# Ten pairs' q and k transposed in 32x32 blocks on VectorE, a third slot for the narrow h, and a new order of stages

**Profiler page.** The page is one execution under the profiler, slowest core; times in us unless marked ns, Lnnn a source line. Parts: engine busy times, 40 slices in busy tenths (PEclk is TensorE's granted clock), DMA queues, the critical chain, the costliest instruction groups (busy, mean ns, idle before and its releaser), DMA issues.

```text
span 802.6 us, 15132 instructions
## 1 busy us (share of the span) xinstructions
PE 791.8 (99%) x6020; PEld 706.7 (88%) x6020; DVE 440.0 (55%) x832; ACT 295.0 (37%) x851; POOL 273.8 (34%) x363
## 2 busy tenths in 40 slices
PE   8999999999999999999999999999999999999997
PEld 7779899999999998887888988888889899898996
DVE  6888876463854457475312231313138976486663
ACT  5757543463345212322311221222124433344332
POOL 3895873577355662220200731432401400000000
PEclk9999999999999999999999999999999999999999
DMA  8874422244050121012060110020100010200102
GB/s 179 224 189 120 92 61 50 67 93 93 16 133 19 49 85 53 1 44 88 2 220 3 34 58 8 1 66 0 66 1 1 2 53 1 66 1 2 53 1 66
DMA packets 79086, 47.36 MB, mean 59 GB/s; under 512 B 60176, under 2 KB 69416, under 8 KB 79016
## 3 DMA queue, kind: packets, MB, share of 16 engines
q1 hardware_dynamic: 77160, 42.01, 19.8%
q10 hardware_dynamic: 1856, 4.39, 1.5%
HBM read 37.99 MB, written 8.40 MB: 58 GB/s over the span
## 4 chain that ended last, share of the span: by engine, by line
PE 89%; POOL 5%; DMA 2%; DVE 1%; ACT 1%; issue 1%; SPq 0%; DVEq 0%; POOLq 0%; ACTq 0%
PE banks L919 17%; PE banks L898 17%; PE banks L1016 13%; PE banks L1033 12%; PE banks L860 7%; PE banks L876 7%; PE banks L819 4%; PE banks L688 2%; PE banks L761 2%; PE banks L788 1%; PE banks L674 1%; PE banks L721 1%; PE banks L745 1%; PE banks L707 1%; PE banks L733 1%
## 5 line engine op out<-in xcount | busy, mean ns | idle before, releaser
L1463 DVE SCALAR_TENSOR_TENSOR hw<-banks,hw 128x512 fp32r<-128x512 f32 (+1 forms) x40 | 25.5, 638 | 143.0 <-ACT hw L1160 143.0
L898 PE MATMUL banks<-unw,w1bH 128*128 128x512 f32 (+1 forms) x320 | 90.7, 368 | 0.0
L919 PE MATMUL banks<-hw,w2bH 128*128 128x512 f32 (+1 forms) x320 | 90.7, 368 | 0.0
L1160 ACT ACTIVATE hw<-banks 128x512 fp32r<-128x512 f32 (+1 forms) x40 | 22.2, 555 | 148.7 <-PE banks L898 148.6
L1016 PE MATMUL banks<-x2H,wiL 128*128 128x288 f32 x256 | 75.4, 295 | 0.0
L1016 PE MATMUL banks<-x2L,wiH 128*128 128x288 f32 x256 | 75.4, 295 | 0.0
L1016 PE MATMUL banks<-x2H,wiH 128*128 128x288 f32 x256 | 75.4, 294 | 0.0
L1821 POOL TENSOR_TENSOR accw<-accw,rstd_bc 128x512 f32<-128x512 f32 (+1 forms) x20 | 23.2, 1184 | 130.7 <-DVE accw L1480 50.5
L898 PEld LDWEIGHTS banks<-unw,w1bH 128*128 128x128 f32 x320 | 58.1, 189 | 10.0
L919 PEld LDWEIGHTS banks<-hw,w2bH 128*128 128x128 f32 x320 | 58.0, 189 | 10.0
L898 PE MATMUL banks<-unw,w1bL 128*128 128x512 f32 (+1 forms) x160 | 58.9, 368 | 0.0
(11 more groups left out here) (200 smaller groups left out, 2086.3 us busy)
## 6 DMA issues: line engine op xcount, KB each, us to landing
qk_in<-in_q SPq DMA_DIRECT2D x32, 144.0 KB, 3.9
qk_in<-in_k SPq DMA_DIRECT2D x32, 144.0 KB, 3.2
v_grp<-in_v SPq DMA_DIRECT2D x16, 288.0 KB
v_win<-in_v SPq DMA_DIRECT2D x32, 122.5 KB
out<-ostage SPq DMA_DIRECT2D x15, 256.0 KB, 2.4
accw<-acc_dram SPq DMA_DIRECT2D x7, 512.0 KB, 4.3
w1araw<-in_moe_w_ch SPq DMA_DIRECT2D x4, 512.0 KB, 5.7
w2araw<-in_moe_w_ch SPq DMA_DIRECT2D x4, 512.0 KB, 5.5
```

What stands on the lines that cost most here:

```text
L898: last = nc.tensor.matmul(wide_bank(m)[:, width(k)], w[wp][:, t, P * m:P * m + P], unw[:, SLOT[t], xp, width(k)], start=(t == 0 and i == 0 ...
L919: last = nc.tensor.matmul(acc_bank(d)[:, width(k)], w[wp][:, m, P * d:P * d + P], h_wide(p)[:, m % 2, xp, width(k)], start=(m == 0 and i = ...
L1160: nc.scalar.activation(h_wide(p)[:, m % 2, 0, cols], wide_bank(m)[:, cols], ACT.Relu).then_inc(hwH_ok, 1)
L1463: nc.vector.scalar_tensor_tensor(h[:, m % 2, 1, cols], wide_bank(m)[:, cols], 0.0, h[:, m % 2, 0, cols].bitcast(F32), ALU.max, ALU.subtrac ...
```

**Starting point.**

| what | before |
|---|---|
| time, median of 3 runs | 805.23 us (805.18 to 805.32) |
| span of the profiled execution | 802.6 us |
| TensorE, matmul busy | 791.8 us (99%), 6020 instructions |
| TensorE, weight load busy | 706.7 us (88%) |
| VectorE busy | 440.0 us (55%) |
| ScalarE busy | 295.0 us (37%) |
| GpSimd busy | 273.8 us (34%) |
| DMA packets | 79086, of them 60176 under 512 bytes, 47.36 MB |
| load of q, of k: 32 issues each, 144 KB | median 3.9 us and 3.2 us from issue to landing |
| share of the chain that ended last | PE 89%, POOL 5%, DMA 2% |

**Task.**

```python
# q, k, v: (4, 8, 576, 64); x: (4, 576, 512)
q_d, k_d, v_d = means over groups of 4 rows of q, k, v
out_up = repeat(softmax(q_d @ k_d.T / 8) @ v_d, 4, axis=2)
scores = where(abs(i - j) < 4, q @ k.T / 8, -1e9)
out_local = softmax(scores) @ v
x = heads side by side of (out_up + out_local)
u = x + real(fft(fft(x, axis=1), axis=2))
un = (u - mean(u)) / sqrt(var(u) + 1e-6)          # over the 512 features
x = u + maximum(un @ w_ch1, 0) @ w_ch2            # w_ch1: (512, 2048)
h = maximum(x @ w_in, 0)                          # w_in: (512, 1024)
conv_out = convolution of h along the sequence with conv_w, width 3
out = (h * sigmoid(conv_out)) @ w_out
```

**Change tried.** Pairs 0 to 5 go as before, but for the scale of 1/8, which moves from the copy of q to the mask and the pooled softmax. For pairs 6 to 15 q and k are loaded in blocks of 32 tokens by 32 features, by four DMAs of 32 partitions each, into a buffer that lies where `qk_in` lay, and one VectorE instruction for q and one for k transposes all blocks straight into `qkT`. TensorE's transposes, ScalarE's copy of q and VectorE's copy of k fall away for these pairs. `PLAN` is in another order throughout (two of its lines are shown on either side). The narrow `h` has three slots, and `contract` reads from the same ones.

```diff
...
-    top_d.9 flip_q.10 mask.9.1 contract.1.2 keep_q.10 top_l.9.0 top_l.9.1 exp_l.9.0 pool_q.10 split.1.3 flip_k.10
+    mask.9.0 load_k.11 pool_k.10 pooled.8 keep_q.10 weigh.8.0 contract.1.2 mask.9.1 keep_up.8 pool_q.10
...
     PQ = 8
+    FT = 6
 
...
     k_v = k.rearrange("b (c two) (t p) d -> (b c) two p t d", two=2, p=QT)
+    SQ = 32
+    BLOCKS = P // SQ
+    q_s = q.rearrange("b (c two) (j p) d -> (b c) two p j d", two=2, p=SQ)
+    k_s = k.rearrange("b (c two) (j p) d -> (b c) two p j d", two=2, p=SQ)
     v_v = v.rearrange("b (c two) s d -> (b c) s two d", two=2)
...
 
+        qk_at = top[0]
         qk_in = sb("qk_in", [QT, 2, NT, 2, Dh])
+        qk_blk = [nc.alloc_sbuf_tensor_at(f"qk_blk{w}", [P, S], F32, offset=qk_at + w * 4 * NT * 2 * Dh) for w in range(2)]
         v_win = [sb(f"v_win{u}", [KW, NL, 2, Dh]) for u in range(2)]
...
         assert scratch_end + 4 * FH <= nc.sbuf_usable_end
+        h_extra = [sb(f"h_extra{n}", [P, CT], F32R) for n in "HL"]
 
...
 
+        def h_tile(part, q, m):
+            slot = (MA * q + m) % 3
+            return h_extra[part][:] if slot == 2 else (hH, hL)[part][:, slot, :]
+
         def halves(which):
...
         vw_loaded = [sem(f"vw_loaded{u}") for u in range(2)]
+        q_landed, k_landed = sem("q_landed"), sem("k_landed")
         consts_set = sem("consts_set")
...
 
+        def landed(n):
+            return 16 * BLOCKS * (n + 1 - FT)
+
         def wide(k):
...
         def _(sp):
...
             def load_q(n):
+                if n >= FT:
+                    if n > FT:
+                        sp.wait_ge(q_kept, n)
+                    else:
+                        sp.wait_ge(q_flipped, n)
+                    for i in range(BLOCKS):
+                        sp.dma_start(square_rows(0, i), squares(q_s, n, i)).then_inc(q_landed, 16)
+                    return
                 at_least(sp, q_flipped, n)
...
             def load_k(n):
+                if n >= FT:
+                    if n > FT:
+                        sp.wait_ge(k_kept, n)
+                    else:
+                        sp.wait_ge(k_flipped, n)
+                    for i in range(BLOCKS):
+                        sp.dma_start(square_rows(1, i), squares(k_s, n, i)).then_inc(k_landed, 16)
+                    return
                 at_least(sp, k_flipped, n)
...
                     sp.dma_start(qk_in[:, 1, :, h, :], k_v[n][h]).then_inc(k_loaded, 16)
+
+            def square_rows(which, i):
+                return qk_blk[which][SQ * i:SQ * i + SQ, :].rearrange("p (j a) -> p j a", a=SQ)
+
+            def squares(src, n, i):
+                h, part = divmod(i, 2)
+                return src[n][h][:, :, SQ * part:SQ * part + SQ]
 
             def load_vg(n):
...
             def flip_p(n, g):
...
                 pe.wait_ge(l_normed, 2 * n + g + 1)
-                if n + 1 < NP:
+                if n + 1 < FT:
                     pe.wait_ge(k_kept, n + 2)
                 else:
-                    pe.wait_ge(pd_kept, n)
+                    at_least(pe, pd_kept, n)
                 for j in range(4):
...
                         last = nc.tensor.matmul(bank[1 + d // 2][:, CT * (d % 2):CT * (d % 2) + CT],
-                                                w[wp][:, m, P * d:P * d + P], (hH, hL)[xp][:, m % 2, :],
+                                                w[wp][:, m, P * d:P * d + P], h_tile(xp, q, m),
                                                 start=(m == 0 and i == 0 and d % 2 == 0),
...
             for name, *args in PLAN:
-                if name == "flip_q":
+                if name == "flip_q" and args[0] < FT:
                     flip_q(*args)
-                elif name == "flip_k":
+                elif name == "flip_k" and args[0] < FT:
                     flip_k(*args)
...
                 at_least(act, q_pooled, n)
-                nc.scalar.mul(halves(0), T[:, :, 0:HS], SCALE).then_inc(q_kept, 1)
+                nc.scalar.copy(halves(0), T[:, :, 0:HS]).then_inc(q_kept, 1)
 
             def exp_d(n):
...
                     last = nc.scalar.activation(probd[n % 2][:, i], pooled_scores(n)[:, i], ACT.Exp,
-                                                bias=ntop_d[n % 2][:, i:i + 1], scale=1.0 / FACTOR**2,
+                                                bias=ntop_d[n % 2][:, i:i + 1], scale=SCALE / FACTOR**2,
                                                 accum_out=sums[n % 2][:, NL + i, 0:1])
...
             def relu(q, m):
                 act.wait_ge(h_full, MA * q + m + 1)
-                nc.scalar.activation(hH[:, m % 2, :], bank[0][:, 0:CT], ACT.Relu).then_inc(hH_ok, 1)
+                nc.scalar.activation(h_tile(0, q, m), bank[0][:, 0:CT], ACT.Relu).then_inc(hH_ok, 1)
 
             def square(b):
...
             for name, *args in PLAN:
-                if name == "keep_q":
+                if name == "keep_q" and args[0] < FT:
                     keep_q(*args)
...
         def _(dve):
 
+            def square_q(n):
+                dve.wait_ge(q_landed, landed(n))
+                dve.wait_ge(scored, 2 * n)
+                dve.wait_ge(q_pooled, n)
+                nc.vector.transpose(qkT[:, 0, :], qk_blk[0][:]).then_inc(q_kept, 1)
+
+            def square_k(n):
+                dve.wait_ge(k_landed, landed(n))
+                dve.wait_ge(scored, 2 * n)
+                dve.wait_ge(k_pooled, n)
+                nc.vector.transpose(qkT[:, 1, :], qk_blk[1][:]).then_inc(k_kept, 1)
+
             def keep_k(n):
...
                 dve.wait_ge(scored, 2 * n + g + 1)
-                nc.vector.tensor_tensor(prob[n % 2][:, group(g)].rearrange("p t k -> p (t k)"),
-                                        SC[:, g, 0:KW * len(TILES[g])],
-                                        band[:, group(g)].rearrange("p t k -> p (t k)"), ALU.add).then_inc(masked, 1)
+                nc.vector.scalar_tensor_tensor(prob[n % 2][:, group(g)].rearrange("p t k -> p (t k)"),
+                                               SC[:, g, 0:KW * len(TILES[g])], SCALE,
+                                               band[:, group(g)].rearrange("p t k -> p (t k)"),
+                                               ALU.mult, ALU.add).then_inc(masked, 1)
 
             def top_d(n):
...
                 dve.wait_ge(d_topped, n + 1)
-                nc.vector.tensor_scalar(ntop_d[n % 2][:], pooled_tops(n), -1.0 / FACTOR**2, None,
+                nc.vector.tensor_scalar(ntop_d[n % 2][:], pooled_tops(n), -SCALE / FACTOR**2, None,
                                         ALU.mult).then_inc(d_negated, 1)
...
             def top_l(n, g):
...
             def split_h(q, m):
                 dve.wait_ge(hH_ok, MA * q + m + 1)
-                nc.vector.scalar_tensor_tensor(hL[:, m % 2, :], bank[0][:, 0:CT], 0.0,
-                                               hH[:, m % 2, :].bitcast(F32), ALU.max, ALU.subtract).then_inc(hL_ok, 1)
+                nc.vector.scalar_tensor_tensor(h_tile(1, q, m), bank[0][:, 0:CT], 0.0,
+                                               h_tile(0, q, m).bitcast(F32), ALU.max, ALU.subtract).then_inc(hL_ok, 1)
 
             def keep_acc(q):
...
             for name, *args in PLAN:
-                if name == "keep_k":
+                if name == "keep_k" and args[0] < FT:
                     keep_k(*args)
+                elif name == "keep_k":
+                    square_k(*args)
+                elif name == "keep_q" and args[0] >= FT:
+                    square_q(*args)
                 elif name == "pool_k":
...
                 elif name == "pool_q" and args[0] < PQ:
```

More of the change, by code:

```diff
@@ L92 @@
[L92 to L106, removed]
@@ L187 @@
-    contract.4.7 round_w.0.2 low_w.0.1 low_w.0.2 wmeans.1.1 round_w.0.3 low_w.0.3 keep_acc.4 expand_w.0.0
-    centre_w1.1.1 store_acc.4 expand_w.0.1 relu_w.0.0 split_w.0.0 centre_w1.1.2 contract_w.0.0 centre_w1.1.3
-    relu_w.0.1 round_w1.1.0 split_w.0.1 low_w1.1.0 sum.0.0 expand_w.0.2 means.0.0 relu_w.0.2 contract_w.0.1 centre.0.0
-    split_w.0.2 means.0.1 expand_w.0.3 centre.0.1 square.0 contract_w.0.2 relu_w.0.3 round_w1.1.1 split_w.0.3 sum.0.1
-    expand_w.0.4 low_w1.1.1 vars.0 relu_w.0.4 contract_w.0.3 sum.1.0 split_w.0.4 means.1.0 expand_w.0.5 means.1.1
@@ L197 @@
-    contract_w.1.1 relu_w.1.2 split_w.1.2 low_w2.1.0 expand_w.1.3 sum.2.1 vars.2 relu_w.1.3 contract_w.1.2 sum.3.0
-    means.3.0 expand_w.1.4 centre.3.0 split_w.1.3 means.3.1 relu_w.1.4 contract_w.1.3 split_w.1.4 centre.3.1
-    low_w2.1.1 square.3 expand_w.1.5 contract_w.1.4 relu_w.1.5 split_w.1.5 sum.3.1 expand_w.1.6 vars.3 relu_w.1.6
-    round_w2.1.2 contract_w.1.5 var_eps split_w.1.6 root round_w2.1.3 rstd expand_w.1.7 round_w1.1.3 low_w2.1.2
-    low_w1.1.3 flip_rstd contract_w.1.6 relu_w.1.7 keep_rstd low_w2.1.3 store_rstd split_w.1.7
+    load_q.0 warm.9 load_k.0 load_vg.0 load_c.0 warm.3 load_c.1 flip_q.0 warm.3 load_q.1 keep_q.0 pool_q.0
@@ new lines @@
```

(118 more changed lines are left out.)

88 lines of the change are left out of this document (removed).

**Outcome.** New time over old: 1.012, so slower.

The changed kernel took 814.53 us (median of 4 runs, 813.71 to 817.97) where the kernel before took 805.22 us: a ratio of 1.012, 95% interval 1.0097 to 1.0143. The forecast was 793 us. The profiled execution has a span of 811.6 us, 9.0 us more than before.

A forecast was written before the change was run, and what follows sets the result against it. TensorE was taken to bound the kernel where the change acts, 80 to 200 us. Removed transposes, 9.4 + 4.1 = 13.5 us, took 805.2 to 791.7 us; with 1 us allowed for new waits, 793 us was predicted, range 788 to 800.

The forecast's parts named there:

- The new order can cost or give a few us ... I allow 1 us of new waits.: First 80 us, where most of TensorE's gaps were said to lie: reordered stages cost or give a few us; 1 us allowed.
- The clock was taken as full: TensorE from 80 to 200 us: busy for 119.29 of 120 us at full granted clock; no clock loss was included.
- 13.5 us of work taken from the engine that is the path.: TensorE loses 120 of 192 q and k transposes, about 0.113 us each: 9.4 us behind 95 us plus 4.1 us before.
- VectorE and ScalarE have room.: From 80 to 200 us: VectorE, little more than half busy, takes some 7.5 us more; ScalarE loses ten copies of 652 ns.
- With one buffer ... it should hide.: Loads of q and k, 3 to 4 us, may take twice that; some 17 us between pairs should hide it.
- The forecast's other side: Small pieces land late, TensorE waits for q, k or GpSimd: 1.5 us a pair, ten pairs, about 807 us; slower 0.08.

**Why the prediction was wrong.**

The forecast was 793 us, faster, since TensorE was the path and lost 13.5 us of work. The kernel became 9.3 us slower. The main cause of that is the new order of stages: with the old order and everything else of the change the kernel took 805.05 us, against 814.53 us with the new one and 805.22 us before. Everything else together, the transposes on VectorE among it, came out even to within 2 us, where the forecast had a gain of 13.5 us.

**"The new order can cost or give a few us ... I allow 1 us of new waits."** This is one of the two steps that failed most: the order cost 9.5 us. (That most of TensorE's gaps before lay in the first 80 us was a misreading too: 5.0 of 10.8 us did.) The new order puts 1 MB of weights and 0.8 MB of tables into the load queue ahead of the seventh pair's q and k, and puts VectorE's transposes of that pair ahead of a copy that TensorE needs and that doesn't depend on them. Issuing the loads of q took 7.6 us, the last blocks landed at 70.1 us, and TensorE stood still for 6.3 us. With those bulk loads behind the pair, q was issued in 1.94 us and that wait fell to 1.0 us. The new order also moved filler matmuls, which compute nothing and keep TensorE busy, away from about 18 us, where TensorE has little to do. With them put back the kernel took 813.39 us; the clock was full between 23 and 33 us in the execution that was profiled and half from about 22 to 32 us in a second kernel with the same fillers, so their part in the loss isn't shown.

**The clock was taken as full.** TensorE ran at full granted clock before; after, it has 0.87 of full speed in the first 40 us and 0.91 in the next, about 7.5 us of matmul time. The account of the profiled executions nearly closes with it: 8.8 us less work (the next step), 9.4 us more idle time and 7.5 us from half clock make 8.1 us, and the span grew by 9.0 us; the other 0.9 us aren't located. The Trainium skill, "TensorE: Matmul & The Clock Gate", Part 1, says that the gate sets the clock by how busy the engine has been of late; the trace agrees: half clock came at about 23 us in a stretch busy for 7.3 of 10 us (15 to 25 us), and in the wait of 6.3 us; before the change the first of these stretches was busy for 9.2 of 10 us and the clock stayed full.

**"13.5 us of work taken from the engine that is the path."** Mis-sized: in a kernel without the 120 transposes whose clock stayed full, TensorE was busy for 783.0 us, 8.8 us below the 791.8 us before. That is 0.073 us for each transpose, where the forecast had 0.113 us from the busy time of that line alone. A likely reason, not tested, is that a line's own busy time includes its overlap with the matmuls around it, which stays when the line goes.

**"VectorE and ScalarE have room."** This is the other step that failed: a share of busy time of little more than half was read as room on VectorE. In the old order, where no block comes late, transposing 32 instead of 576 columns on VectorE took the kernel from 805.05 to 799.21 us: 20 instructions of 0.57 us less, 11.4 us in all, were worth 5.8 us. Some 2.5 us of these came through the clock, which was then full throughout: with whole transposes and four fillers in a wait at 62 us, which kept the clock nearly full too, the kernel took 802.53 us. VectorE works through its list in order, and a transpose of 770 ns ahead of the subtraction that TensorE waits for delays TensorE, however idle VectorE is elsewhere. TensorE, with less to do, arrived sooner at results that came later. So of the 13.5 us that the transposes were to give, 4.7 us were not there, 5.8 us went to VectorE's transposes and the clock behind them, and about 2.8 us, by difference, to waits for other results (an estimate from the medians and busy times above). The Trainium skill, "VectorE: DVE Perf Modes", The three transpose paths, says that VectorE transposes in 32x32 blocks only and writes to SBUF; the trace agrees: one instruction of 770 ns writes the 128x576 of `qkT` from the loaded blocks, without a copy from PSUM.

**"With one buffer ... it should hide."** In steady state it did: with the old order no VectorE transpose waited for a load. With the new order VectorE waited 9.9 us in all for blocks at five transposes, 5.2 us of it at the first pair that uses them, behind the bulk loads, and the other 4.7 us between 153 and 181 us. The forecast's other side, small pieces that land late for 1.5 us a pair over ten pairs, about 807 us, had the right mechanism in part, but the pieces were late because of what stood ahead of them, and the loss came at single pairs and in the clock.

Repairs of single places in the new order moved most of the loss rather than ended it: the bulk loads later 814.9 us (v windows then came late), the seventh pair later in every queue with the fillers back 815.6 us (the eighth pair then came late), the cast of weights later 810.9 us (3.6 us won, clear of the spread), that with the bulk loads later 811.6 us. That the order costs 9.5 us is shown; how the 9.5 us divide among its places isn't, since each repair brought up the next wait. The third slot of the narrow h, the smaller pieces of the loads and the moved scale were not tried by themselves; with the old order they and the transposes together came out even.
